# Routed experts: activation rows stored with permuted columns, gathered as quarter rows and turned on VectorE in place of TensorE

## The diff under test

The dense result is evacuated with its columns permuted: `(p, r, c, i)` in place of `(p, c, r, i)`. The token's two numbers go to a table `metas` of their own, so a row is 512 floats. For a unit, SyncE loads, beside `uid`, the token numbers a second time in four small transfers that put numbers 32a+j on partition 32q+j, GpSimd computes 4 * number + q, and four indirect transfers fetch quarter rows: block a holds on partition 32q+j the quarter q of token 32a+j. One `V.transpose` by 32x32 blocks makes of this the layout that the transposes on TensorE made; `x_units` is gone, and its place in PSUM too. The two numbers come by a gather of their own (`gather_meta`), which waits for the scatter that used the buffer last. The gate weights for the router are loaded in the order that fits the permuted columns.

```diff
-    rows = nc.dram_tensor("rows", (N + 1, DM + META), F32).ap()
+    rows = nc.dram_tensor("rows", (N + 1, DM), F32).ap()
+    metas = nc.dram_tensor("metas", (N + 1, META), F32).ap()
...
                 sp.dma_start(uid[:, r:r + 1], lists[bass.ds(at_list, P), :]).then_inc(ids_in[r], 16)
+                for quad in range(4):
+                    sp.dma_start(uid4[32 * quad:32 * quad + 32, r, :].unsqueeze(2),
+                                 lists[bass.ds(at_list, P), :].rearrange("(a j) o -> j a o", j=32),
+                                 allow_slow_non_contiguous=True).then_inc(ids_in[r], 16)
...
+            sp.wait_ge(o_mm, TG * TILES)
             load_ids(0, 0)
             load_ids(1, 1)
...
             def next_ids(u, r, n):
-                sp.wait_ge(gathered[r], 16 * n + 16)
+                sp.wait_ge(gathered[r], 64 * n + 64)
+                sp.wait_ge(meta_in[r], 16 * n + 16)
                 load_ids(u + 2, r)
...
-            def gather(r, n):
-                pool.wait_ge(ids_in[r], 16 * n + 16)
+            def gather(u, r, n):
+                pool.wait_ge(ids_in[r], 80 * n + 80)
+                if not (isinstance(n, int) and n == 0):
+                    pool.wait_ge(gathered[r], 64 * n)
                 pool.sem_inc(pool_passed, 1)
-                written = rows[0:N - TILE, :] if isinstance(n, int) and 2 * n + r < EARLY else rows
-                pool.indirect_dma_start(xrow[:, r, :], None, written,
+                nc.gpsimd.tensor_scalar(uq[:, r, :], uid4[:, r, :], 4.0, quadrant[:, 0:1], ALU.mult, ALU.add
+                                        ).then_inc(uq_set, 1)
+                pool.wait_ge(uq_set, u + 1)
+                pool.sem_inc(pool_passed, 1)
+                quarters = written(rows, r, n).rearrange("t (q n) -> (t q) n", q=4)
+                for a in range(4):
+                    pool.indirect_dma_start(xrow[:, r, a, :], None, quarters,
+                                            bass.IndirectOffsetOnAxis(ap=uq[:, r, a:a + 1], axis=0)
+                                            ).then_inc(gathered[r], 16)
+            def gather_meta(r, n):
+                pool.wait_ge(ids_in[r], 80 * n + 80)
+                if not (isinstance(n, int) and n == 0):
+                    pool.wait_ge(scattered[r], 16 * n)
+                pool.sem_inc(pool_passed, 1)
+                pool.indirect_dma_start(umeta[:, r, :], None, written(metas, r, n),
                                         bass.IndirectOffsetOnAxis(ap=uid[:, r:r + 1], axis=0)
-                                        ).then_inc(gathered[r], 16)
+                                        ).then_inc(meta_in[r], 16)
...
             def unit(u, r, n, ahead=True):
                 if ahead:
-                    pool.wait_ge(ux_tr, u + 1)
-                    pool.wait_ge(umeta_set, u + 1)
-                    gather(r, n + 1)
+                    gather_meta(1 - r, n + r)
+                    pool.wait_ge(ux_turned, u + 1)
+                    gather(u + 2, r, n + 1)
                 scatter(u, r, n)
...
-                nc.scalar.activation(y_sb[:, m, :], psAcc[m][:, :], ACT.Copy).then_inc(y_set, 1)
+                nc.scalar.activation(in_chunks(y_sb[:, m, :]), psAcc[m][:, :].rearrange("p (c r i) -> p c r i", c=CH, r=4),
+                                     ACT.Copy).then_inc(y_set, 1)
...
+            def ux_turn(u, r, n):
+                dve.wait_ge(gathered[r], 64 * n + 64)
+                V.transpose(out=x_turned_u.rearrange("p c (a j) -> p c a j", j=32),
+                            in_=xrow[:, r, :, :].rearrange("p a (c i) -> p c a i", c=CH)).then_inc(ux_turned, 1)
             def ux(u, r, n):
+                ux_turn(u, r, n)
                 dve.wait_ge(ux_hi, u + 1)
-                V.tensor_tensor(uxT[:, 1, :, :], psQ[:, :].rearrange("p (c n) -> p c n", c=CH),
-                                uxT[:, 0, :, :].bitcast(F32), ALU.subtract).then_inc(ux_lo, 1)
-                if not (isinstance(n, int) and n == 0):
-                    dve.wait_ge(scattered[r], 16 * n)
-                V.tensor_copy(umeta[:, r, :].bitcast(I32), xrow[:, r, DM:DM + 2].bitcast(I32)
-                              ).then_inc(umeta_set, 1)
+                V.tensor_tensor(uxT[:, 1, :, :], x_turned_u, uxT[:, 0, :, :].bitcast(F32), ALU.subtract
+                                ).then_inc(ux_lo, 1)
...
-            def x_units(u, r, n):
-                pe.wait_ge(gathered[r], 16 * n + 16)
-                if isinstance(u, int) and u == 0:
-                    pe.wait_ge(lg_set, TG * (TILES - 1))
-                else:
-                    pe.wait_ge(ux_lo, u)
-                for cc in range(CH):
-                    mm = pe.transpose(psQ[:, cc * P:(cc + 1) * P], xrow[:, r, cc * P:(cc + 1) * P], ident[:, :])
-                mm.then_inc(ux_tr, 1)
...
             def unit(u, r, n, ahead=True):
                 h_transpose(u, 0)
                 h_unit(u, 1)
-                if ahead:
-                    x_units(u + 1, 1 - r, n + r)
                 y_unit(u, 0)
```

More of the change, by code:

```diff
@@ L120, in attention_dense_moe_routed_moe @@
         A2 = 2 * KN + 3 * DM
-        RW = DM + META
-        xrow = AR[:, A2:A2 + 2 * RW].rearrange("p (s n) -> p s n", s=2)
-        h_sb = AR[:, A2 + 2 * RW:A2 + 2 * RW + F2].rearrange("p (s n) -> p s n", s=2)
+        xrow = AR[:, A2:A2 + 2 * DM].rearrange("p (s a n) -> p s a n", s=2, a=4)
+        x_turned_u = qT
+        h_sb = AR[:, A2 + 2 * DM:A2 + 2 * DM + F2].rearrange("p (s n) -> p s n", s=2)
         out_sb = y_yT[:, 0:2 * DM].rearrange("p (s n) -> p s n", s=2)
@@ L144, in attention_dense_moe_routed_moe @@
         meta = sb("meta", [P, TG, META])
-        umeta = sb("umeta", [P, 2, 2])
         uid = sb("uid", [P, 2], I32)
+        quadrant = sb("quadrant", [P, 1])
         padmeta = sb("padmeta", [1, META])
+        umeta = kvbd[:, 0, 0, 0:2 * META].rearrange("p (s n) -> p s n", s=2)
+        uid4 = kvbd[:, 0, 1, 0:8].bitcast(I32).rearrange("p (s a) -> p s a", s=2)
+        uq = kvbd[:, 0, 2, 0:8].bitcast(I32).rearrange("p (s a) -> p s a", s=2)
         k_first = pairs(AR[:, A2:A2 + KN])
@@ L172, in attention_dense_moe_routed_moe @@
         pad = tab_mem[:, 0:SLOTS // P]
-        wgq = tab_mem[:, SLOTS // P:SLOTS // P + CH * 2 * E].bitcast(F32).rearrange("p (c e) -> p c e", c=CH)
+        wg_rows = tab_mem[:, SLOTS // P:SLOTS // P + CH * 2 * E].bitcast(F32).rearrange("p (c e) -> p c e", c=CH)
         wide_mem = tab_mem[:, 0:2 * P + 2 * E].bitcast(F32)
@@ L260, in attention_dense_moe_routed_moe @@
         gathered = [sem("gathered0"), sem("gathered1")]
-        ux_tr = sem("ux_tr")
+        ux_turned = sem("ux_turned")
+        uq_set = sem("uq_set")
         ux_hi = sem("ux_hi")
         ux_lo = sem("ux_lo")
-        umeta_set = sem("umeta_set")
+        meta_in = [sem("meta_in0"), sem("meta_in1")]
         uh_mm = sem("uh_mm")
@@ L299, in turned, with in_chunks @@
         def turned(x):
+            return x.rearrange("p (r c i) -> p c r i", r=4, c=CH)
+        def in_chunks(x):
             return x.rearrange("p (r c i) -> p c r i", r=4, c=CH)
@@ L439, in store_meta @@
                 sp.wait_ge(meta_set, 2 * t + 2)
-                sp.dma_start(rows[bass.ds(TILE * t, TILE), DM:DM + META].rearrange("(m p) n -> p m n", p=P),
+                sp.dma_start(metas[bass.ds(TILE * t, TILE), :].rearrange("(m p) n -> p m n", p=P),
                              meta[:, :, :]).then_inc(meta_saved, 16)
@@ L452, in _ @@
             for r, src in enumerate((w_gate, w_og)):
-                sp.dma_start(wg[:, :, r * E:(r + 1) * E],
+                sp.dma_start(wg_rows[:, :, r * E:(r + 1) * E],
                              src.rearrange("(c p) e -> p c e", p=P)).then_inc(small_in, 16)
                 for quad in range(4):
-                    sp.dma_start(wgq[32 * quad:32 * quad + 32, :, r * E:(r + 1) * E],
+                    sp.dma_start(wg[32 * quad:32 * quad + 32, :, r * E:(r + 1) * E],
                                  src[P * quad:P * quad + P, :].rearrange("(c i) e -> i c e", c=CH)).then_inc(small_in, 16)
             load_dense(2)
-            sp.dma_start(rows[N:N + 1, 0:DM].rearrange("o (p n) -> p (o n)", n=META),
+            sp.dma_start(rows[N:N + 1, :].rearrange("o (p n) -> p (o n)", n=META),
                          meta[0:DM // META, 0, :]).then_inc(small_in, 16)
-            sp.dma_start(rows[N:N + 1, DM:DM + META], padmeta[:, :]).then_inc(small_in, 16)
+            sp.dma_start(metas[N:N + 1, :], padmeta[:, :]).then_inc(small_in, 16)
             load_dense(3)
@@ L604, in _ @@
                            allow_small_or_imprecise_dtypes=True).then_inc(consts, 1)
+            for quad in range(4):
+                link(nc.gpsimd.memset(quadrant[32 * quad:32 * quad + 32, :], float(quad)))
             st0 = stage1[:, 0, :].rearrange("p (t c n) -> p t c n", t=2, c=CH)
@@ L633, in _, with written @@
             pool.wait_ge(small_in, 192)
-            def gather(r, n):
-                pool.wait_ge(ids_in[r], 16 * n + 16)
```

(42 more changed lines are left out.)

## The computation

```
kv = einsum('bhsd,bhse->bhde', k, v); out = einsum('bhsd,bhde->bhse', q, kv)   # 8 x 8 x 576 x 64
x  = out / sqrt(mean(out*out, -1) + 1e-6) * g_norm        # then as (4608, 512)
h  = x @ w_in;  x = (max(h,0) + alpha*min(h,0)) @ w_out   # d_ff 2048
logits = x @ w_gate;  e = argmax(logits);  gate_w = softmax(logits)[e]
eom = sigmoid(x @ w_output_gate)
out[tokens of e] = gate_w * eom[:, e] * (relu(x @ w1[e]) @ w2[e])              # w1 512x1024, w2 1024x512
```

## The kernel as it stood

| what | value |
|---|---|
| time, median of 3 runs | 1448.68 us (1448.04 to 1449.7) |
| the profiled execution | 1445.7 us, span 1443.9 us |
| TensorE busy | 1416.5 us, 98% of the span |
| TensorE weight loads busy | 1229.8 us |
| VectorE, ScalarE, GpSimd busy | 762.2, 490.5, 127.2 us |
| chain that ended last | TensorE 91% |
| mean granted TensorE clock | 0.996 |

### Profiler output for the unedited kernel

The page is one execution under the profiler, slowest core; times in us unless marked ns, Lnnn a source line. Parts: engine busy times, 40 slices in busy tenths (PEclk is TensorE's granted clock), DMA queues, the critical chain, the costliest instruction groups (busy, mean ns, idle before and its releaser), DMA issues.

```text
span 1443.9 us, 27574 instructions
## 1 busy us (share of the span) xinstructions
PE 1416.5 (98%) x8389; PEld 1229.8 (85%) x8390; DVE 762.2 (53%) x1876; ACT 490.5 (34%) x1032; POOL 127.2 (9%) x143
## 2 busy tenths in 40 slices
PE   7899999999999999999999999999999999999997
PEld 6788889888898989898989898878888888888885
DVE  4587666676666576666676755662141124344411
ACT  4432333323332323232323221442252234354522
POOL 2000000000000000000000000121111111111111
PEclk9999999999999999999999999999999999999999
DMA  7443232213333213333211112532141124344410
GB/s 225 111 102 99 78 99 79 67 45 99 79 95 83 66 46 99 79 89 88 60 52 45 45 45 31 191 118 90 44 147 52 43 91 148 102 154 156 158 43 33
DMA packets 172321, 128.96 MB, mean 89 GB/s; under 512 B 95098, under 2 KB 135690, under 8 KB 172236
## 3 DMA queue, kind: packets, MB, share of 16 engines
q1 hardware_dynamic: 163676, 105.43, 26.7%
q0 software_dynamic: 7872, 21.09, 4.6%
q10 hardware_dynamic: 688, 1.33, 0.2%
HBM read 100.59 MB, written 28.51 MB: 89 GB/s over the span
## 4 chain that ended last, share of the span: by engine, by line
PE 91%; DVE 2%; DMA 2%; SPq 2%; ACT 2%; issue 1%; POOL 0%; POOLq 0%; ACTq 0%; DVEq 0%
PE psAcc L1478 26%; PE psH L1466 26%; PE psAcc L1601 15%; PE psH L1580 15%; PE psO L1590 2%; PE psO L1415 2%; PE psQ L1561 1%; PE psO L1385 1%; SPq L383 1%; SPq L428 1%; DMA lists<-meta,slot 1%; PE psY L1434 1%; DMA AR<-rows,uid 1%; DVE W L1081 0%; PE psQ L1443 0%
## 5 line engine op out<-in xcount | busy, mean ns | idle before, releaser
L1466 PE MATMUL psH<-XG,W 128*128 128x384 f32 x2304 | 434.9, 337 | 3.9 <-DVE W L1083 2.1
L1478 PE MATMUL psAcc<-W,XG 128*128 128x512 f32 x1728 | 435.8, 397 | 0.1
L1466 PEld LDWEIGHTS psH<-XG,W 128*128 128x128 f32 x2304 | 409.7, 188 | 20.6 <-issue 4.5
L1478 PEld LDWEIGHTS psAcc<-W,XG 128*128 128x128 f32 x1728 | 317.2, 188 | 68.5 <-issue 7.8
L780 ACT ACTIVATE XG<-AR 128x128 fp32r<-128x128 f32 (+1 forms) x384 | 132.1, 364 | 538.0 <-DVE AR L1113 537.9
L1580 PE MATMUL psH<-W,XG 128*128 (+1 forms) x996 | 250.4, 400 | 1.1 <-DVE W L1091 0.9
L1601 PE MATMUL psAcc<-W,XG 128*128 (+1 forms) x984 | 242.0, 395 | 0.0
L1110 DVE TENSOR_SCALAR AR<-psH,acol 128x384 f32<-128x384 f32 x192 | 118.4, 617 | 220.9 <-PE psH L1466 215.5
L1580 PEld LDWEIGHTS psH<-W,XG 128*128 128x128 f32 x996 | 180.8, 188 | 38.4 <-DVE W L1091 1.3
L1601 PEld LDWEIGHTS psAcc<-W,XG 128*128 128x128 f32 x984 | 181.6, 188 | 37.3 <-issue 0.6
L1289 DVE TENSOR_TENSOR XG<-psO,XG 128x512 fp32r<-128x512 f32 x82 | 56.6, 690 | 215.4 <-ACT XG L838 215.4
(11 more groups left out here) (206 smaller groups left out, 820.7 us busy)
## 6 DMA issues: line engine op xcount, KB each, us to landing
AR<-in_moe_w_dram SPq DMA_DIRECT2D x68, 512.0 KB, 4.7
AR<-in_k_dram SPq DMA_DIRECT2D x16, 576.0 KB, 4.2
rows<-AR SPq DMA_DIRECT2D x36, 256.0 KB, 2.1
AR<-rows SPq DMA_DIRECT2D x132, 64.0 KB, 2.0
AR<-in_v_dram SPq DMA_DIRECT2D x14, 576.0 KB, 5.9
xr<-AR SPq DMA_DIRECT2D x30, 256.0 KB, 5.5
AR<-xr SPq DMA_DIRECT2D x120, 64.0 KB, 2.0
AR<-in_q_dram SPq DMA_DIRECT2D x112, 48.0 KB, 2.2
```

The lines of the kernel that those rows point to most:

```text
L1466: mm = pe.matmul(psH[f % 2][:, 0:TILE], w_in_v[:, wp, cc, f * P:(f + 1) * P], xT[:, b, xp, cc, :], start=(cc == 0 and (wp, xp) == PARTS[0] ...
L1478: mm = pe.matmul(psAcc[m][:, :], gT[:, f % 2, gp, m * P:(m + 1) * P], w_out_v[:, wp, f, :], start=(f == 0 and (gp, wp) == PARTS[0]), stop= ...
```

## On the chip

Change in run time: +2.0%.

| what | before | after |
|---|---|---|
| time, median | 1448.36 us (4 runs, 1444.57 to 1449.7) | 1477.51 us (4 runs, 1472.4 to 1478.38) |
| ratio after / before | | 1.0205, 95% interval 1.0184 to 1.0225 |
| the profiled execution | 1445.7 us, span 1443.9 | 1472.4 us, span 1470.6 |
| TensorE busy | 1416.5 us, 98% | 1410.8 us, 96% |
| GpSimd busy | 127.2 us | 329.9 us |

What follows compares the result with a forecast made beforehand. The prediction took TensorE to bound the expert units, busy 98% of the span. Its terms, -23 + 5 + 7 = -11 us from 1448.7, gave about 1437 us, with a range of 1425 to 1452 us.

Steps and rivals of the forecast that it cites:

- The gain: Expert units, TensorE: removing the four transposes of x saves 0.55 us a unit, 23 us over 42 units.
- VectorE's part: Expert units: one added block transpose, about 0.7 us less a small copy, only lengthens the latency of x.
- The step that failed: Expert units: last landing about 11 to 14 us after the scatter, fits quiet units; loaded ones cost 0 to 1 us, 5 in all.
- the 5 to 7 us added: GpSimd's chain: four gathers in place of one and wider loads of numbers put the last landing 5 to 7 us later.
- the 4.5 us from which the forecast started: Kernel before, in the stretch shown: the gather goes out 4.5 us after the scatter, held by the token numbers.
- The term for the first units: Units 0, 3 and 4, without slack: 2 to 4 us lost each, partly the same wait, 7 us in all.
- The losing case: Chain exceeds two units in 21 loaded units, 1 us each; first units lose 10: about 1457 us; slower by over 0.2%: 0.17.

## Afterwards

### Why the prediction was wrong

The main cause: the rows of x came too late for TensorE, because GpSimd issues six transfers per unit in one fixed order, in which the four quarter gathers come after the landing of a scatter and after the gather of the pairs (each token's gate weight and number), and because the token numbers that they need were themselves late. With the same transfers in another order and the numbers loaded two units earlier the kernel took 1445.8 us in place of 1477.5. With one gather of whole rows per unit in place of four of quarter rows it took 1444.3 us.

- **The gain was nearly right.** It was put at 0.55 us a unit, 23 us in all. With the TensorE transposes taken out and nothing put in their place, the kernel took 1427.3 us beside 1447.1, 20 us less, and in the changed kernel quiet units ran at 11.86 us in place of 12.35: 0.49 us each.
- **VectorE's part was right in the loop.** It was said that 0.7 us more there only lengthen the latency of x. The kernel before with an unused turn added on VectorE took 1446.8 us, no change. What was missed is that a turn which waits for its rows also holds all that stands behind it on VectorE: at the start TensorE waited 5.41 us for expert weights (0.90 us in the kernel before) and 6.64 us for the table of units in this way.
- **The step that failed: the time from a scatter to the last landing of the next rows, put at "11 to 14 us" against a need at about 13 us, and priced at 0 to 1 us in some units, 5 us in all.** The need was about right: in a unit with weights in flight TensorE waited 1.77 us for rows whose turn began 15.9 us after the scatter, so the turn had to begin at 14.1 us. The landing was not. In quiet units the turn began 12.0 us after the scatter, but eleven times in loaded stretches it began 15.8 to 18.9 us after the scatter. Three things were missed:
  - The starting point. 11 less 5 and 14 less 7 put the landing of the one gather of before at 6 to 7 us after the scatter. The rows of the kernel before give 8: out 4.5 us after the scatter, and 3.5 us from issue to use (948.88 to 952.37). With the 5 to 7 us added that is 13 to 15 us, at or past the need in every unit. (Quiet units did better, because the gather of the pairs went out at 3.5 us and the last quarter was used 1.6 us after the end of its issue.)
  - The loaded stretch. There the issues were stretched from 0.95 to 1.39 and 1.96 us, and from the end of the last one to its use it took 3.7 to 5.2 us, in quiet units 1.6 at most.
  - The numbers. SyncE asks for them behind the weight loads; ten times GpSimd waited for them last, 44.5 us in all, and the gather of the pairs then went out 5.2 to 5.8 us after the scatter in place of 3.5.

  The wait for the scatter's landing was inside the 4.5 us from which the forecast started, but was put down to the token numbers. The row of the gather of before names VectorE's copy of the two numbers per token, and that copy had itself waited for the landing:

```profile
1204.78 0.17 DVE L1284 COPY umeta<-AR 128x2 int32<-128x2 int32 x1 [0.80 <-DMA out_dram<-AR,umeta]
```

  Above all, an overrun does not stay within its unit: GpSimd reaches the next scatter late, and SyncE the next numbers. After unit 10, 14 units lost 33 us together, 2.4 us each, over six times the 5 us allowed.
- **The term for the first units was half of the truth.** 7 us were allowed, "2 to 4 us each" in three places. The fourth scatter was 15.3 us late, 16.7 us beside the kernel without any turn. Edits there were worth 15.7 us: with the gathers of units 2 and 3 sent early, and two pieces of expert weights split ahead of the first turn, the kernel with the other order and the early numbers went from 1445.8 to 1436.0 us, with the table of units early to 1430.1 us.
- **The losing case was named but priced low.** It said that scatter, numbers, five gathers and splitting exceed two units in loaded units, 1 us in each of 21, 1457 us. The mechanism is the one that the runs show; the price per unit was 2.4 us, in 14 units. And it was taken for the unlikely case although, by the forecast's own numbers, only half a microsecond lay between the middle of "11 to 14 us" and the need at 13.
- **Not allowed for: the clock.** From 905 us on, every wait of TensorE over 2.1 us in the profiled execution was followed by a slow group of 12 matmuls, seven in all, at 4.3 to 4.9 us in place of 3.0. They add up to 11 us, a good third of the outcome, and the kernel before has none there. The granted clock was 0.59 to 0.67 over these seven groups (0.51 from 919.50 to 923.50 us), and 1.00 over four groups behind waits of 1.61 to 2.03 us.

The sum with the measured terms, from the scatters and with the kernel without any turn as the mark: its last scatter is 17.8 us earlier than before (1418.1 beside 1435.9); against it the changed kernel loses 16.7 us up to the fourth unit and 31.4 us from there to the last; 3.6 us come back after the last scatter. -17.8 + 16.7 + 31.4 - 3.6 = 26.7 us, the difference of the spans. The clock's 11 us lie within these terms.

Which part of the chain counts can be told only by taking away two things at once. The numbers loaded two units earlier alone left 1478.3 us; the quarters ahead of the pairs alone made it 1548.8 us, by a loop over the shared number buffer of 13.9 us a round; both together gave 1445.8 us. With the wait for the scatter's landing put back into that kernel it was 1465.8 us, so the landing is worth 20 us of the 32 between 1478.3 and 1445.8.

What stays open: that VectorE's splits are what stretches GpSimd's issues was seen in the rows and not tried by itself. Nor was the longer landing in loaded stretches tried by itself, or the part of the first units' loss that each edit there took away.

### What to carry to other kernels

When work moves off the bounding engine, its data may come later: follow the whole chain of the new path in program order (waits on earlier transfers, buffers that must be free, issues, landing, the engine that waits in order) in the busiest stretch, and compare it with the time at which the bounding engine wants the result. If two waits stand side by side, taking away either can show nothing or make it worse, as here; change both before a cause is ruled out. Here four issues on GpSimd were affordable, in an order that put what TensorE waits for first, with indices loaded well ahead: 1430.1 us, 1.2% faster than the kernel before.

### What the runs showed of the hardware

- Idle time of TensorE cost up to 1.85 us more than itself: after waits of 2.14, 3.20 and 5.41 us the next 12 matmuls took 4.60, 4.30 and 4.85 us; after waits of 1.77 and 2.03 us they took 3.00 and 3.01. The length of the wait alone does not decide it: in the run with one gather of whole rows a wait of 1.79 us was followed by 4.61 us, and waits of 1.83 and 1.97 us by 2.99 and 3.00. The Trainium skill, "TensorE: Matmul & The Clock Gate", section "HAM oscillation — how this bites in real kernels", describes work that starts at the low clock after every wait for a DMA. The trace, where most waits were for VectorE, agrees for the seven of 2.14 us and more, with the granted clock at 0.51 from 919.50 to 923.50 us, and not for the shorter ones.
- A gather of 128 rows cost GpSimd 0.95 us and a gap of 0.30 us whether a row was 2 KB or 512 B (0.99 us before, 0.95 us after), and up to 1.97 us while VectorE subtracted two SBUF tensors of expert weights. In the changed kernel 47 gathers were issued beside such a subtraction, and 35 of them took 1.17 us or more; of the 167 others 4 did. The Trainium skill, "GPSIMD Engine Reference", section "Specifications", has the SBUF interfaces shared with VectorE, with contention when its instruction has two SBUF inputs. The rows agree in the main (12 of the 47 took 0.95 to 1.00 us all the same), but no run here separated it.
- The landing of a 256 KB scatter was waited for 2.5 us in quiet units and once 4.1 us (998.18) soon after weight loads; that wait, put ahead of the gathers in the kernel that took 1445.8 us, cost 20 us by itself.
